# Expert weights prepared layer by layer instead of chunk half by chunk half

## The edit

The two halves in which a new expert's weights are prepared are now its layers. The half of the first layer (w1 columns of all eight chunks) is split in the turn of the former expert's first tile, behind the split of the next input and ahead of the ReLU; the half of the second layer (w2 columns) is split in the next turn, at the place where chunks 4 to 7 were. Each operation has 512 columns instead of 1024, and there are sixteen per expert on each of the two engines instead of eight. w2 has semaphores of its own, for which TensorE waits ahead of the second layer, and for which it reads one more table entry into a register per tile. The loads keep their sizes, but all of w1 is asked for before w2.

```diff
-        def half_split(eng, todo, part, half):
+        def half_split(eng, todo, part, a):
 
             new, between, other = todo
             with eng.If(new == 1):
-                for c in range(HC // 2 * half, HC // 2 * (half + 1)):
-                    part(other, between, c)
+                for c in range(HC):
+                    part(other, between, c, a)
...
-            def load_chunk(e, c, dst, s):
-                sp.dma_start(dst[:, 0:DM], w1_v[:, bass.ds(e, 1), c // 2, c % 2, :].rearrange("p e f -> p (e f)")
-                             ).then_inc(s, 16)
-                sp.dma_start(dst[:, DM:CW], w2_v[:, bass.ds(e, 1), c, :].rearrange("p e f -> p (e f)")
-                             ).then_inc(s, 16)
+            def load_part(e, c, a, dst, s):
+                src = (w1_v[:, bass.ds(e, 1), c // 2, c % 2, :], w2_v[:, bass.ds(e, 1), c, :])[a]
+                sp.dma_start(dst[:, DM * a:DM * a + DM], src.rearrange("p e f -> p (e f)")).then_inc(s, 16)
 
             def load_expert1(c):
-                load_chunk(1, c, w_raw[:, 1, c, :, :].rearrange("p a f -> p (a f)"), raw1_s[c])
+                for a in range(2):
+                    load_part(1, c, a, w_raw[:, 1, c, :, :].rearrange("p a f -> p (a f)"), raw1_s[c])
...
-                load_chunk(2, c, raw(c), raw_s[c])
+                for a in range(2):
+                    load_part(2, c, a, raw(c), raw_s[a][c])
...
             with sp.Fori(3, E, 1) as e:
-                for c in range(HC):
-                    sp.wait_ge(w_low, e * HC + (c + 1 - HC))
-                    load_chunk(e, c, raw(c), raw_s[c])
+                for a in range(2):
+                    for c in range(HC):
+                        sp.wait_ge((w_low, w2_low)[a], e * HC + (c + 1 - HC))
+                        load_part(e, c, a, raw(c), raw_s[a][c])
             n = HC * (E - 1)
             for j in range(2):
                 sp.wait_ge(w_low, n + j + 1)
+                sp.wait_ge(w2_low, n + j + 1)
...
+            pool.sem_inc(w2_low, HC)
...
-            def high_part(slot, between, c):
-
-                act.wait_ge(raw_s[c], between * 32 + 32)
-                act.activation(w_hi[:, bass.ds(slot, 1), c, :, :].rearrange("p s a f -> p (s a f)"),
-                               raw(c), ACT.Copy).then_inc(w_high, 1)
+            def high_part(slot, between, c, a):
+
+                act.wait_ge(raw_s[a][c], between * 16 + 16)
+                act.activation(w_hi[:, bass.ds(slot, 1), c, a, :].rearrange("p s f -> p (s f)"),
+                               raw(c)[:, DM * a:DM * a + DM], ACT.Copy).then_inc(part_high[a], 1)
 
...
                     half_split(act, todo, high_part, 1)
                 if not first:
                     todo = next_weights(act, t)
+                    half_split(act, todo, high_part, 0)
                 act.wait_ge(l1_ps, t + 1)
                 for n in range(2):
...
                     act.activation(hid_hi[:, 4 * n:4 * n + 4, :].rearrange("p k s -> p (k s)"),
                                    bank[2 + n][:, :], ACT.Copy).then_inc(mh_hi, 1)
-                if not first:
-                    half_split(act, todo, high_part, 0)
...
-            def second(t, par, before):
+            def second(t, par, before, expert):
 
                 if not (isinstance(t, int) and t < 3):
                     pe.wait_ge(my_sb, t - 2)
                 for c in range(HC):
                     if c % 4 == 0:
                         pe.wait_ge(mh_lo, 2 * t + (c // 4 - 1))
+                        pe.wait_ge(w2_low, expert * HC + (c + 4))
                     for h_, w_ in ((hid_hi, w_hi), (hid_hi, w_lo), (hid_lo, w_hi)):
                         m = mm(bank[6 + par][:, :], h_[:, c, :], weights(w_, before, c, 1),
...
                     before = pe.value_load(tile_tab[0:1, 1, bass.ds(t - 1, 1)], min_val=0, max_val=1)
+                    last = pe.value_load(tile_tab[0:1, 4, bass.ds(t - 1, 1)], min_val=0, max_val=E - 1)
                     turn_hidden(t)
...
-                    second(t, (r + 1) % 2, before)
+                    second(t, (r + 1) % 2, before, last)
 
             def finish(t, par):
                 turn_hidden(t)
-                second(t, par, (E - 1) % 2)
+                second(t, par, (E - 1) % 2, E - 1)
 
             pe.wait_ge(w_low, HC)
...
-            def low_part(slot, between, c):
-
-                dve.wait_ge(w_high, between * HC + (HC + c + 1))
-                dve.tensor_tensor(w_lo[:, bass.ds(slot, 1), c, :, :].rearrange("p s a f -> p (s a f)"), raw(c),
-                                  w_hi[:, bass.ds(slot, 1), c, :, :].rearrange("p s a f -> p (s a f)").bitcast(F32),
-                                  ALU.subtract).then_inc(w_low, 1)
-
-            def expert1_low(c):
+            def low_part(slot, between, c, a):
+
+                dve.wait_ge(part_high[a], between * HC + (c + 1))
+                dve.tensor_tensor(w_lo[:, bass.ds(slot, 1), c, a, :].rearrange("p s f -> p (s f)"),
+                                  raw(c)[:, DM * a:DM * a + DM],
+                                  w_hi[:, bass.ds(slot, 1), c, a, :].rearrange("p s f -> p (s f)").bitcast(F32),
+                                  ALU.subtract).then_inc((w_low, w2_low)[a], 1)
+
+            def expert1_low(c, a):
 
                 dve.wait_ge(w1_high, c + 1)
-                dve.tensor_tensor(w_lo[:, 1, c, :, :].rearrange("p a f -> p (a f)"),
-                                  w_raw[:, 1, c, :, :].rearrange("p a f -> p (a f)"),
-                                  w_hi[:, 1, c, :, :].rearrange("p a f -> p (a f)").bitcast(F32),
-                                  ALU.subtract).then_inc(w_low, 1)
+                dve.tensor_tensor(w_lo[:, 1, c, a, :], w_raw[:, 1, c, a, :], w_hi[:, 1, c, a, :].bitcast(F32),
+                                  ALU.subtract).then_inc((w_low, w2_low)[a], 1)
 
             def tile(t, r, t0, k):
                 first = fixed(t, 0)
...
                     todo = next_weights(dve, t - 1)
                 x_low(t + 1, r + 1)
                 if first or fixed(t, 1):
-                    for c in range(HC // 2 * t, HC // 2 * (t + 1)):
-                        expert1_low(c)
+                    for c in range(HC):
+                        expert1_low(c, t)
                 else:
                     half_split(dve, todo, low_part, 1)
                 if not first:
                     todo = next_weights(dve, t)
+                    half_split(dve, todo, low_part, 0)
                 if not first:
                     copy_rows(t, (r + 1) % 2)
                 for n in range(2):
...
                                       bank[2 + n][:, :],
                                       hid_hi[:, 4 * n:4 * n + 4, :].rearrange("p k s -> p (k s)").bitcast(F32),
                                       ALU.subtract).then_inc(mh_lo, 1)
-                if not first:
-                    half_split(dve, todo, low_part, 0)
 
             expert_tiles(dve, tile, copy_rows)
```

More of the change, by code:

```diff
@@ L221, in build @@
         w_low = sem("w_low")
+        w2_low = sem("w2_low")
+        part_high = [sem(f"part_high{a}") for a in range(2)]
         w_tmp = sem("w_tmp")
@@ L253, in build @@
         rt_p = sem("rt_p")
-        raw_s = [sem(f"raw_s{i}") for i in range(HC)]
+        raw_s = [[sem(f"raw_s{a}{i}") for i in range(HC)] for a in range(2)]
         raw1_s = [sem(f"raw1_s{i}") for i in range(HC)]
@@ L472, in _ @@
                 sp.wait_ge(w_low, n + j + 1)
+                sp.wait_ge(w2_low, n + j + 1)
                 gv = raw(j).rearrange("p (a k f) -> p a k f", a=2, k=KD)
-                sp.dma_start(gv[:, 0, :, :], wg_v[:, :, j * P:(j + 1) * P]).then_inc(raw_s[j], 16)
-                sp.dma_start(gv[:, 1, :, :], wv_v[:, :, j * P:(j + 1) * P]).then_inc(raw_s[j], 16)
+                sp.dma_start(gv[:, 0, :, :], wg_v[:, :, j * P:(j + 1) * P]).then_inc(raw_s[0][j], 16)
+                sp.dma_start(gv[:, 1, :, :], wv_v[:, :, j * P:(j + 1) * P]).then_inc(raw_s[0][j], 16)
             sp.wait_ge(w_low, n + 3)
+            sp.wait_ge(w2_low, n + 3)
             sp.dma_start(raw(2).rearrange("p (j f) -> p j f", j=2),
-                         wo.rearrange("(j p) f -> p j f", p=P)[:, 0:2, :]).then_inc(raw_s[2], 16)
+                         wo.rearrange("(j p) f -> p j f", p=P)[:, 0:2, :]).then_inc(raw_s[0][2], 16)
             for i in range(NI):
@@ L630, in _ @@
             pool.wait_ge(w_low, HC * E)
+            pool.wait_ge(w2_low, HC * E)
             for j in range(2):
                 split(gv_hi[j][:, :, :, :].rearrange("p a k f -> p (a k f)"),
-                      gv_lo[j][:, :, :, :].rearrange("p a k f -> p (a k f)"), raw(j), raw_s[j],
-                      32 * (E - 1), j).then_inc(w_pool, 1)
+                      gv_lo[j][:, :, :, :].rearrange("p a k f -> p (a k f)"), raw(j), raw_s[0][j],
+                      16 * (E - 2) + 32, j).then_inc(w_pool, 1)
             for j in range(2):
```

(4 more changed lines are left out.)

## What the kernel has to compute

```python
x = attention(x, state)              # 8 batches x (512 + 32) rows = 4352 tokens of 512
expert_idx = np.argmax(logits, axis=1)
for e in range(8):                   # experts: 512 -> 1024 -> 512
    mask = expert_idx == e
    h = np.maximum(x[mask] @ w1[e], 0.0)
    out[mask] = gate_w[mask, None] * (h @ w2[e])
g = out @ w_gate                     # 512 -> 1536
return (g / (1 + np.exp(-g)) * (out @ w_val)) @ w_out
```

## The kernel as it stood

| what | value |
|---|---|
| time, median of 3 runs | 1529.34 us (1528.65 to 1531.76) |
| profiled execution: time | 1532.03 us |
| profiled execution: span | 1530.0 us |
| TensorE (PE) busy | 1497.5 us, 98% of the span |
| TensorE weight loads (PEld) busy | 1263.2 us, 83% |
| VectorE (DVE) busy | 475.9 us, 31% |
| ScalarE (ACT) busy | 425.3 us, 28% |
| GpSimd (POOL) busy | 187.8 us, 12% |
| mean granted TensorE clock | 0.993 of full speed |

### Profiler output for the unedited kernel

How to read it: one execution, slowest core, us unless ns; L and a number is a source line. 1 busy time by engine, 2 the same in 40 slices (tenths; PEclk the granted TensorE clock), 3 DMA queues, 4 the chain that set the end, 5 groups by cost and what they waited for, 6 DMA issues and landing times.

```text
span 1530.0 us, 23913 instructions
## 1 busy us (share of the span) xinstructions
PE 1497.5 (98%) x7626; PEld 1263.2 (83%) x7627; DVE 475.9 (31%) x760; ACT 425.3 (28%) x715; POOL 187.8 (12%) x283
## 2 busy tenths in 40 slices
PE   8999899999899999999999999999999999999998
PEld 8788888888688888788888888888888888888887
DVE  4777742224444244233311112112111121211211
ACT  5554422224344244223321111211212112112121
POOL 3323310000000010321101001010010110100000
PEclk9999899999999999999999999999999999999999
DMA  4663641114354142033210000000101001001000
GB/s 112 162 178 86 228 159 43 42 41 151 112 190 151 41 151 76 29 91 117 76 35 14 21 28 14 28 21 9 35 15 35 14 15 36 14 8 40 2 28 15
DMA packets 97194, 101.74 MB, mean 66 GB/s; under 512 B 41048, under 2 KB 65112, under 8 KB 97120
## 3 DMA queue, kind: packets, MB, share of 16 engines
q1 hardware_dynamic: 85872, 71.60, 15.5%
q0 software_dynamic: 5920, 19.40, 4.3%
q10 hardware_dynamic: 5328, 9.70, 1.7%
HBM read 71.32 MB, written 29.36 MB: 66 GB/s over the span
## 4 chain that ended last, share of the span: by engine, by line
PE 92%; DVE 2%; ACT 2%; issue 1%; POOL 1%; DMA 1%; ACTq 0%; DVEq 0%; SPq 0%; POOLq 0%
PE banks L908 86%; PE banks L1126 2%; PE banks L1115 1%; PE banks L1186 1%; PE banks L970 1%; PE banks L955 0%; POOL prob L575 0%; PE banks L1029 0%; ACT prob L769 0%; PE banks L1008 0%; DMA orow<-ys,cur_idx 0%; ACT xrow L729 0%; DMA x_in<-in_x 0%; DVE junk L1280 0%; ACT w_hi L817 0%
## 5 line engine op out<-in xcount | busy, mean ns | idle before, releaser
L908 PE MATMUL banks<-xt_hi,gv_hi 128*128 128x512 f32 (+1 forms) x864 | 329.2, 381 | 0.0
L908 PE MATMUL banks<-xt_hi,gv_lo 128*128 128x512 f32 (+1 forms) x864 | 326.4, 378 | 0.0
L908 PE MATMUL banks<-xt_lo,gv_hi 128*128 128x512 f32 (+1 forms) x864 | 326.2, 377 | 0.0
L1552 DVE TENSOR_TENSOR hm<-hm,banks 128x512 f32<-128x512 f32 (+1 forms) x108 | 71.1, 658 | 554.9 <-PE banks L908 554.4
L908 PEld LDWEIGHTS banks<-xt_hi,gv_lo 128*128 128x128 f32 x864 | 162.5, 188 | 30.5
L908 PEld LDWEIGHTS banks<-xt_lo,gv_hi 128*128 128x128 f32 x864 | 162.7, 188 | 29.6
L908 PEld LDWEIGHTS banks<-xt_hi,gv_hi 128*128 128x128 f32 x864 | 162.6, 188 | 29.5
L887 ACT ACTIVATE hm<-banks 128x512 f32<-128x512 f32 (+1 forms) x108 | 62.0, 574 | 361.2 <-PE banks L908 354.9
L908 PE MATMUL banks<-o_hi,ht_hi 128*128 128x512 f32 x408 | 159.1, 390 | 0.9 <-DVE ht_lo L1554 0.8
L908 PE MATMUL banks<-o_lo,ht_hi 128*128 128x512 f32 x408 | 158.9, 389 | 0.0
L908 PE MATMUL banks<-o_hi,ht_lo 128*128 128x512 f32 x408 | 158.8, 389 | 0.0
(11 more groups left out here) (202 smaller groups left out, 1752.5 us busy)
## 6 DMA issues: line engine op xcount, KB each, us to landing
raw_a<-in_moe_w SPq DMA_DIRECT2D x48, 256.0 KB, 4.6
raw_b<-in_moe_w SPq DMA_DIRECT2D x48, 256.0 KB, 5.0
ys<-yrow ACTq DMA_DIRECT2D x37, 256.0 KB
x_in<-in_x SPq DMA_DIRECT2D x32, 256.0 KB, 4.4
w_raw<-in_moe_w SPq DMA_DIRECT2D x32, 256.0 KB, 4.3
x<-xrow SPq DMA_DIRECT2D x32, 256.0 KB, 4.1
out<-orow SPq DMA_DIRECT2D x32, 256.0 KB, 2.3
raw_gv<-in_moe_w_gate SPq DMA_DIRECT2D x10, 256.0 KB, 3.0
```

Of the source, the lines that this page charges most:

```text
L908: return pe.matmul(o, lhs, rhs, start=start, stop=stop)
L1552: dve.tensor_tensor(hm[:, 0:n * P], hm[:, 0:n * P], bank[1][:, 0:n * P], ALU.mult).then_inc(hmul, 1)
```

## A guess before measuring

TensorE, busy 98% of the span, was taken to set the end; 1529.3 less 8.8 for the break plus 1.5 coming back gave 1522.0, put at 1522.5 us for small delays, range 1519.5 to 1527 (faster 0.81).

## On the chip

Change in run time: -0.45%.

The kernel after takes 1523.62 us (median of 10 runs, 1522.84 to 1528.36), the kernel before beside it 1531.61 us (10 runs, 1528.57 to 1533.54). The ratio is 0.9955, 95% interval 0.9943 to 0.9966: some 6.9 us less, between 5.2 and 8.7. It goes with the means of the runs, 1531.0 and 1524.1 us; the medians are 8.0 us apart. The profiled spans are 1521.7 and 1530.0 us.

The account below looks back on a forecast made before the run.

Parts of the forecast that it names:

- The break: TensorE's chain from 394.96 to 428.20 us, from the one-tile expert's tile to a later start: 8.8 us lost, forecast to go.
- What comes back: Next turn, with the new expert's second half and the following expert's first: ReLU late for its transposes, 1.5 us charged.
- the other turns: Other turns of new experts: ReLU moves from about 400.4 to 401.9 us, against transposes near 405.9, so no cost.
- The other side: TensorE's one more register read per tile, 0.30 us, unhidden in some 36 tiles: 10.8 us, so 1533; slower had 0.08.
- The sum: Whole kernel: 1529.3 - 8.8 + 1.5 = 1522.0 us, put at 1522.5 for small delays.

## Afterwards

### Why the prediction was right

The main cause: one expert, the third, has 64 tokens, one tile. (The last has one tile too, but no expert follows it.) In the kernel before, the next expert's weights were split behind that tile's last work on ScalarE and VectorE, when TensorE already wanted them, and 8.8 us were lost there, 6.3 of them idle. The changed kernel splits the first layer's weights earlier, within the one tile's own turn, and loses 1.3 us in their place. That is 7.4 us between the two traces, and the measured ratio of 0.9955 is 6.9 us. With two tiles made the least for each expert, both kernels take the same time (1546.13 and 1546.86 us), so the gain hangs on the one-tile expert. The intervals of these two are some 3 us to each side and would not show a smaller effect of the rest of the change.

- **The break goes.** Forecast: 8.8 us, because both engines finish the w1 half before the next tile starts near 407.2 us. Right, though 1.66 of the 8.8 us were a lower clock behind the idle time, which the forecast did not tell from waiting; it went with the idle time. They finish at 403.6 and 405.9 us. I had 401.9 and 404: ScalarE's first piece started 1.7 us behind the input's split, in which its sequencer read registers (three times 0.28 and 0.15 us), and eight pieces of 512 columns took 4.28 us where four of 1024 took 3.90. The slack covered both.
- **What the earlier place does that grouping by layers doesn't.** The forecast took them as one. With the w1 half split by layers but at the old place the kernel took 1527.59 us (ratio 0.9968) and lost 5.3 us at the one-tile expert. So grouping alone gives 3.4 of the 7.4 us: TensorE waits for two chunks before each group of first-layer products, these two are now w1 alone, and the first product came at 410.67 us instead of 412.09. The place gives the other 4.0: the 5.3 us go and 1.3 come back.
- **What comes back.** Forecast: 1.5 us, the ReLU of the next turn behind sixteen pieces. Measured 1.3 us, with 1.06 of it a wait of the transposes for that ReLU. The size and the wait were right; that the ReLU's place alone is what costs was not. With the w1 pieces put behind the ReLU on ScalarE, 1.7 us were lost instead, in a wait for the low part of the hidden rows. VectorE has as many pieces in that turn, its copy of the output rows and the hidden rows' split follow them, and the input's split ahead of them came 1.6 us later, since VectorE's pieces of the turn before had waited for ScalarE's. From the input's split to the hidden rows' split it is 13.6 us in both orders, where a tile has 12.24: I take it that the turn is too full, which two orders suggest and do not prove. By the Trainium skill, page "PSUM — Partial Sum Buffer", section "Engine vs sequencer instructions", the queues of ScalarE and VectorE are strictly first in, first out; the trace agrees for ScalarE: in the kernel after, the last of the products that the ReLU reads had started by 412.2 us, and the ReLU came at 418.45, when the last piece was ending.
- **In the other turns the later ReLU was forecast to be free.** Right: in the turn where the w1 pieces stand alone ahead of it, it moved from 400.6 to 403.5 us, 1.6 us later than I had it, and still 1 us ahead of its transposes at 405.6. The starts of tiles stay 12.24 to 12.25 us apart.
- **The other side, a register read per tile that isn't hidden (10.8 us).** It did not come: tiles keep 12.24 us in the kernel after. Only once, at 578.7 us, does TensorE stand still, for 0.56 us of issue time, and about 0.35 us are lost. All four profiles of kernels with the change's added instructions have such a gap between 577 and 583 us, and neither of the two without them has; whether the added instructions make it was not tried.
- **The sum.** Forecast 6.8 us, measured 6.9 (5.2 to 8.7). In the traces the start of the last second layer moves from 650.28 to 642.99 us, 7.3 us, which is 8.8 - 1.3 - 0.35 and 0.2 us of small shifts. The profiled spans differ by another 1.0 us behind it, in a stage that the change does not touch; this is inside the spread of the runs. The forecast time, 1522.5 us against 1523.62, is partly luck: its base, 1529.3 us, was the median of three runs and lies 2.3 us under that of ten, and by the medians the gain was 8.0 us and not 6.8.
- **What the sum rests on.** The 8.8 us were read from one execution of 1532.03 us. Of the ten runs of the kernel before, six took 1531.5 to 1533.5 us and four 1528.6 to 1529.3. In nine later ones the three up to 1530.05 us had a mean granted clock of 0.994 to 0.995, the six others 0.992 to 0.993. So the shorter ones may not have had the lower clock behind the idle time; no trace of one is there to show it.

### What to carry to other kernels

Look for the shortest group, not the mean one: work that is prepared "during the first tile of the former group" is hidden only if that group has a second tile. When a loop is software-pipelined, find for each buffer the earliest turn in which its old contents are dead; here w1's half was free one turn before w2's, by the order of the products, and splitting along that line is what let half of the work go earlier. And where two lots of preparation fall into one turn, look at both engines before moving a wanted operation ahead of them on one: here that moved the loss to the other engine (1.7 us instead of 1.3). Less work in that turn, or a new order on both engines, was not tried.

### What the runs showed of the hardware

An idle gap of TensorE cost more than its length. After 4.88 us idle the granted clock was 0.53 from 412.0 to 415.5 us and eight products took 1.66 us more than at full speed. With 3.43 us idle it was 0.57 from 412 to 416 us, and one block of 48 products took 12.82 us instead of 10.93. After the 1.06 us wait of the kernel after, the clock stayed at 1.00 and the next block took 10.92 us. Each of these is one gap in one execution. Pieces of 512 columns instead of 1024 cost ScalarE 0.38 us more per half of an expert (4.28 against 3.90 us).
